# Moving the chunk copies and half of the weight splits to VectorE, and reordering its masks, in an attention and two-layer kernel

## What was changed

The copies of the 16 whole chunks go from ScalarE to VectorE, where they stand between the row tops of tile s and the mask of tile s-1. The mask of a whole tile s-1, which stood ahead of the row tops of tile s, now stands behind them. The low part of the weights' first half (`w_in`) goes from GpSimd to VectorE, near the end of a slot; the second half (`w_out`) stays on GpSimd.

```diff
 # GpSimd
             def low_weights(f):
                 pool.wait_ge(w_high, f + 1)
-                pool.tensor_tensor(w_tile(w_lo, f)[:, 0:DM], w_raw(f)[:, 0:DM],
-                                   w_tile(w_hi, f)[:, 0:DM].bitcast(F32), ALU.subtract
-                                   ).then_inc(w_in_low, 1)
 # ScalarE
-            def copy_rows(c):
-                w = CHUNK_AT[c % 4][2]
-                if c >= 2:
-                    act.wait_ge(stored[c % 2], stored_up_to(c - 1, c % 2))
-                act.wait_ge(out_ready, c + 1)
-                copy(o_sum[:, c % 2, 0:w], outs_of(c)[0:HD, 0:w]).then_inc(out_summed, 1)
...
-                if c is not None and c < WHOLE_CHUNKS:
-                    copy_rows(c)
 # VectorE, in sum_rows(c)
+                if c < WHOLE_CHUNKS:
+                    dve.wait_ge(out_ready, c + 1)
+                    dve.tensor_copy(o_sum[:, c % 2, 0:w], outs_of(c)[0:HD, 0:w]).then_inc(out_summed, 1)
+                    return
...
+            def low_weights(f):
+                dve.wait_ge(w_high, f + 1)
+                dve.tensor_tensor(w_tile(w_lo, f)[:, 0:DM], w_raw(f)[:, 0:DM],
+                                  w_tile(w_hi, f)[:, 0:DM].bitcast(F32), ALU.subtract).then_inc(w_in_low, 1)
 # VectorE, the loop over slots
             for s in range(SLOTS):
-                if 0 <= s - 1 < WHOLE_TILES:
-                    mask(s - 1)
                 if s < TILES:
                     row_tops(s)
                 c = chunk_weighed(s - 1)
-                if c is not None and c >= WHOLE_CHUNKS:
+                if c is not None:
                     sum_rows(c)
-                if WHOLE_TILES <= s - 1 < TILES:
+                if 0 <= s - 1 < TILES:
                     mask(s - 1)
                 if s < TILES:
                     threshold(s)
...
                 if WHOLE_TILES <= s - LAG < TILES:
                     low_probs(s - LAG)
+                if s in WEIGHTS_AT:
+                    low_weights(WEIGHTS_AT[s])
```

## The program it belongs to

```python
# attention: q, k, v are 4 x 8 x 576 x 64
scores = scale * np.matmul(q, k.transpose(0, 1, 3, 2))
thresh = np.max(scores, axis=-1, keepdims=True) - tau
scores = np.where(scores >= thresh, scores, -1000000000.0)
scores = scores - np.max(scores, axis=-1, keepdims=True)
attn = np.exp(scores)
attn = attn / (np.sum(attn, axis=-1, keepdims=True) + 1e-09)
x = np.matmul(attn, v)            # then 2304 tokens x 512
# first layer: 512 -> 2048 -> 512
h = x @ w_in; r = np.maximum(h, 0.0); x = (r * r) @ w_out
# second layer: 512 -> 2048 -> 512
h = x @ w2_in; sp = np.log1p(np.exp(np.minimum(h, 20.0)))   # h where h > 20
out = (h * np.tanh(sp)) @ w2_out
```

## The kernel as it stood

| | before |
|---|---|
| time, median of 3 runs | 1150.88 us (1150.73 to 1150.89) |
| time of the profiled execution, its span | 1150.88 us, 1149.1 us |
| PE busy | 1105.6 us (96%) |
| DVE busy | 759.2 us (66%) |
| ACT busy | 645.4 us (56%) |
| POOL busy | 586.2 us (51%) |
| mean granted TensorE clock | 0.994 |

### Its profile

How to read it: one execution, slowest core, us unless ns; L and a number is a source line. 1 busy time by engine, 2 the same in 40 slices (tenths; PEclk the granted TensorE clock), 3 DMA queues, 4 the chain that set the end, 5 groups by cost and what they waited for, 6 DMA issues and landing times.

```text
span 1149.1 us, 21018 instructions
## 1 busy us (share of the span) xinstructions
PE 1105.6 (96%) x7472; PEld 1040.9 (91%) x7472; DVE 759.2 (66%) x1977; ACT 645.4 (56%) x1230; POOL 586.2 (51%) x657
## 2 busy tenths in 40 slices
PE   5998899999999999999999999899999999999998
PEld 4776799999999999999999999889999999999997
DVE  5776677777677667676631014588787777878775
ACT  5786566665656566656543236555555555555554
POOL 5887788666766677676644445322222222222222
PEclk9999999999999999999999999999999999999999
DMA  5454322112222212121010204500101001010000
GB/s 147 130 153 113 92 74 72 53 49 70 55 71 58 60 47 81 44 69 53 20 50 11 92 2 146 156 19 1 56 1 56 1 1 56 1 55 1 28 1 28
DMA packets 73545, 65.33 MB, mean 57 GB/s; under 512 B 26080, under 2 KB 58848, under 8 KB 73440
## 3 DMA queue, kind: packets, MB, share of 16 engines
q1 hardware_dynamic: 68528, 58.98, 17.9%
q10 hardware_dynamic: 4912, 5.01, 1.3%
HBM read 49.81 MB, written 14.16 MB: 56 GB/s over the span
## 4 chain that ended last, share of the span: by engine, by line
PE 86%; DVE 4%; ACT 4%; issue 2%; DMA 2%; POOL 1%; SPq 0%; POOLq 0%; ACTq 0%; DVEq 0%
PE acc L130 8%; PE acc L131 8%; PE acc L132 8%; PE hidden L130 7%; PE hidden L132 7%; PE hidden L131 7%; PE pT L935 6%; PE scores L130 3%; PE scores L132 3%; PE scores L131 3%; PE pT L130 3%; PE pT L132 3%; PE pT L131 3%; PE outs L964 3%; PE outs L965 3%; PE scores L924 3%
## 5 line engine op out<-in xcount | busy, mean ns | idle before, releaser
L531 POOL TENSOR_TENSOR g_lo<-g,g_hi 128x384 fp32r<-128x384 f32 x96 | 97.9, 1020 | 314.0 <-ACT g_hi L562 314.0
L505 POOL TENSOR_SCALAR probs<-probs,inv_sum,flat 128x576 f32<-128x576 f32 x144 | 120.6, 839 | 130.8 <-DVE inv_sum L781 130.5
L130 PE MATMUL hidden<-x_hi,w_hi 128*128 128x256 f32 x576 | 170.6, 296 | 2.3 <-DVE x_lo L806 1.6
L130 PE MATMUL acc<-g_hi,w_hi 128*128 128x256 f32 x576 | 163.9, 285 | 0.2 <-POOL g_lo L526 0.2
L131 PE MATMUL acc<-g_lo,w_hi 128*128 128x256 f32 x576 | 162.9, 283 | 0.0
L132 PE MATMUL acc<-g_hi,w_lo 128*128 128x256 f32 x576 | 162.8, 283 | 0.0
L132 PE MATMUL hidden<-x_hi,w_lo 128*128 128x256 f32 x576 | 162.7, 282 | 0.0
L131 PE MATMUL hidden<-x_lo,w_hi 128*128 128x256 f32 x576 | 162.5, 282 | 0.0
L745 DVE TENSOR_SCALAR_CACHE_REDUCE s_neg<-scores 128x576 f32<-128x576 f32 x126 | 95.0, 754 | 71.5 <-PE scores L925 71.3
L521 POOL TENSOR_TENSOR rg<-rg 128x256 f32<-128x256 f32 x144 | 98.4, 683 | 75.4 <-ACT rg L636 74.5
L562 ACT ACTIVATE pt_hi<-pT 128x640 fp32r<-128x640 f32 x108 | 76.3, 707 | 71.0 <-PE pT L935 67.4
(11 more groups left out here) (116 smaller groups left out, 3106.5 us busy)
## 6 DMA issues: line engine op xcount, KB each, us to landing
k_raw<-kT SPq DMA_DIRECT2D x64, 144.0 KB, 2.9
q_raw<-qT SPq DMA_DIRECT2D x62, 144.0 KB, 3.0
y<-w_in SPq DMA_DIRECT2D x26, 256.0 KB, 2.8
y<-w_out SPq DMA_DIRECT2D x26, 256.0 KB, 3.1
x_raw<-x SPq DMA_DIRECT2D x36, 128.0 KB, 2.1
x<-y ACTq DMA_DIRECT2D x9, 512.0 KB, 2.9
x_raw<-x SPq DMA_DIRECT2D x6, 768.0 KB, 5.1
out<-y SPq DMA_DIRECT2D x18, 256.0 KB, 2.4
```

Of the source, the lines that this page charges most:

```text
L130: pe.matmul(out, a_hi, b_hi, start=first, stop=False, **flags)
L505: pool.tensor_scalar(probs[:, t, :], probs[:, t, :], inv_sum[:, t:t + 1], flat[:, t:t + 1], ALU.mult, ALU.add).then_inc(probs_ready, 1)
L531: pool.tensor_tensor(g2_lo[:, k % GRING, :], g2[:, k % 2, :], g2_hi[:, k % GRING, :].bitcast(F32), ALU.subtract).then_inc(g2_split, 1)
```

## Measured

Run time went up by 2.9%.

The changed kernel takes 1184.56 us (median of four runs, 1182.19 to 1186.69) against 1150.89 us: 33.7 us more, a ratio of 1.029 (95% interval 1.0268 to 1.0312). The profiled execution took 1182.92 us with a span of 1181.1 us.

What follows compares the result with a forecast made beforehand. VectorE's and ScalarE's loop was taken to set the pace, afterwards row tops, mask and scores in series; three turns of nine slots give about +25 us, start and transition about 3: 1178 us, range 1156 to 1192.

Steps and rivals of the forecast that it cites:

- Sum per turn: Steady part of the whole-tile stage: nine slots take 32 us, 8 more than before, allowing for work that catches up.
- The three slots with a weight split: Three of nine slots: VectorE waits for ScalarE's high weights, then subtracts; slots take 3.8, 5.3 and 5.6 us.
- The three others with a copy: Slots where VectorE awaits the last weighing matmuls, copies (0.4 us), then masks: about 3.4 us each.
- The three plain ones: Plain slots: row tops, mask and scores in series, 0.83 + 0.84 + 0.65 and hand-overs, 2.4 us each.
- The mis-sized term: Start and transition to the first layer: about 3 us added, less certain than the steady part.
- The failed step: Steady part before: VectorE's and ScalarE's loop sets 2.64 us a slot; TensorE alone needs some 21 us for nine.
- the rival that I named: Waits on ScalarE and TensorE mostly ended when reached; removed exponential waits shorten slots, kernel about 1142 us; faster 0.09.
- the wait for the weighing matmuls ahead of the mask: In four of nine slots VectorE stands until the last weighing matmuls (1.3 to 1.8 us) are through.
- The subtraction's own time: VectorE's subtraction after the high weights, three of nine slots: 0.65 to 0.75 us, from 805 ns for 640 columns.

## Looking back

### Why the prediction was right, and which step of it failed

The main cause of the 33.7 us is that the low part of the first layer's `w_in` was put on VectorE at the end of the very slot in which ScalarE writes the high part last. VectorE takes its work in order, so the next tile's row tops and masks, and with them TensorE's next scores, stand behind ScalarE's exponential and copies. With the subtraction one slot later, and no work taken away, the changed kernel took 1165.78 instead of 1184.56 us; with it back on GpSimd 1161.77 us. The copies behind the new mask order make about 8 us more, the order by itself 1.6.

- **Direction and size.** The forecast was slower, 1178 us in a range of 1156 to 1192; 1184.56 us were measured. The loss lies in the first 36 tiles, as forecast, and stays to the end.
- **Sum per turn.** I had put nine slots at 32 us, 8 more than before; they take 32.8, 9.0 more. The three slots with a weight split were put at 3.8, 5.3 and 5.6 us, 14.7 together; from row tops to row tops they take 3.56, 4.79 and 5.58, 13.9 together. In one of them a chunk is copied too. The three others with a copy were put at 3.4 each; they take 2.78, 3.40 and 3.79. The three plain ones were put at 2.4 each; they take 2.38, 2.44 and 4.09. So the terms were a little high for the weights and too low for one plain slot, and that the sum came within 0.8 us owes something to luck.
- **A term put at nothing: TensorE's clock.** The plain slot of 4.09 us is one in which TensorE ran at the lower level, 0.51 of full speed, for 3.4 us; the same slot at a clock of 1.00 took 2.99 us. About 1.1 us of the 32.8 are that. The forecast had no term for it; at full speed a turn would take about 31.7 us, by estimate.
- **The mis-sized term.** Start and transition were put at 3 us beside 25 for three turns. They made 7.0. The second mask starts 2.5 us later than before (at 15.67 instead of 13.21 us), the one 27 tiles behind it 29.4 us later (114.20 instead of 84.83), and the last whole tile's 33.9 us later. So the start costs 2.5 us, three turns 26.9, and the last seven whole tiles 4.5. In the transition the granted clock was also lower, 0.84 from 132 to 170 us against 0.92 from 98 to 140 us before; how much of the 4.5 us that makes is open.
- **The failed step: what paced the kernel before.** I said that the loop of row tops, exponential and mask set 2.64 us a slot, and that TensorE could do nine slots in about 21 us. TensorE was already the pace: in a turn of 23.76 us it was busy for 21.9 and waited only 2.2 us for others, and its rows make at least 65% of the chain of waits in that turn, against 7% each for the mask and the exponential. With only the masks moved behind the row tops, VectorE's waits for the exponential vanished (6.1 us in a turn became 0.2) and a turn took 23.75 us, because 5.7 us of waits for scores took their place. So the rival that I named, 1142 us from those removed waits, had no gain to draw on: the new order alone took 1153.56 us. The forecast of the loss did not rest on this step, since the new chain of hand-overs is longer than TensorE's work either way.
- **The copies.** I took the wait for the weighing matmuls ahead of the mask as a cost, and it is one, but only with the new order: with the old order the copies on VectorE gave 1151.09 us against 1152.19 beside it; with the new order they add 8 us.
- **The subtraction's own time.** It was put at 0.65 to 0.75 us, and 0.69 is what it takes in two of the three slots. Where GpSimd is in the middle of another subtraction it takes 1.12 us. Both it and the wait count: a bare wait for the high weights at the same place in the old kernel cost 11 us, wait and subtraction together 20. In a turn of the old kernel that is 3.1 us for the wait, 2.3 for the work and 1.2 for the lower clock that came with it.

### What to carry to other kernels

Work moved to an engine with idle time is cheap only if its input is there when its turn comes: here it cost 5.8 us a turn where VectorE had to wait for it, and 0.7 us one slot later, for the same three subtractions. Before moving it, look up when the producer writes the input within the slot and what stands behind the new place in the queue; if that is what feeds the busiest engine, issue the work one slot later. And an engine's idle time is worth something only if the engine it feeds is waiting: swapping two operations so that a 6 us wait goes away gave nothing here, because TensorE had set the pace and VectorE only waited for something else. Where the busiest engine is made to wait, look at its granted clock too: here 1.1 us of a 9.0 us loss were that.

### What the runs showed of the hardware that I had not expected

When VectorE and GpSimd each subtract with both inputs in SBUF, the one that starts later takes longer. GpSimd's subtraction for `w_out` (128 x 512) takes 1.27 to 1.29 us when it starts before VectorE's (all six from 53.6 to 100.1 us in the changed kernel with VectorE's one slot later). In the changed kernel it starts 0.05 us behind VectorE's of 91.36 us; and VectorE's of 112.08 us, which takes 1.12 us, begins while GpSimd is still on the queries:

```profile
91.41 1.77 POOL L510 TENSOR_TENSOR w_lo<-rg,w_hi 128x512 fp32r<-128x512 f32 x1 [0.42 <-ACT w_hi L559]
...
111.25 1.41 POOL L494 TENSOR_TENSOR q_split<-q_raw,q_split 64x576 fp32r<-64x576 f32 x1 [0.89 <-ACT q_split L559]
```

With VectorE's subtraction one slot later:

```profile
72.36 1.28 POOL L510 TENSOR_TENSOR w_lo<-y,w_hi 128x512 fp32r<-128x512 f32 x1
72.76 1.43 DVE L793 TENSOR_TENSOR w_lo<-y,w_hi 128x512 fp32r<-128x512 f32 x1
```

What the later one loses follows what the earlier one still had to run. GpSimd's at 91.41 us had 0.64 us of VectorE's ahead of it and took 0.49 us more than 1.28. VectorE's at 112.08 had 0.58 us of GpSimd's ahead and took 0.45 more than 0.67, VectorE's fastest; the one at 72.76 had 0.88 ahead and took 0.76 more. The Trainium skill, "SBUF — State Buffer", section "Who interferes with whom", says that a VectorE instruction with two inputs in SBUF contends with a GpSimd instruction that reads SBUF, that the port pair they share is an exclusive lock, and that issue order decides who blocks. The trace agrees: each time the one that started later is the slower one, by the other's remaining time less 0.12 to 0.15 us. GpSimd's longer time cost nothing here that a run shows; VectorE's longer time lay on the chain.
